# One rounding and one low-part instruction for the hidden values of both layers

### What is the reference?

```python
w = exp(weight_gen - max(weight_gen)); w = w / (sum(w) + 1e-9)
x = einsum("bshk,bskhg->bshg", w, windows_of_7(x)).reshape(8192, 192)

h = x @ w_in                                  # layer 1, 192 x 2048
P = a[0] + a[1] * h + a[2] * h**2 + a[3] * h**3
Q = 1 + abs(b[0]) * abs(h) + abs(b[1]) * h**2
x = (P / (Q + 1e-6)) @ w_out                  # 2048 x 192

h = x @ w_in2                                 # layer 2
y = (h * clip(h + 3, 0, 6) / 6) @ w_out2
```

### Which lines change?

One tile `work` now holds the buffers of layer 1's g (`neg_g`) and layer 2's (`gate`) at a fixed distance, and one tile `g_split` holds all high and low parts. Where both layers have a chunk, ScalarE rounds both with one instruction over two stretches of 512 columns, and GpSimd subtracts both with one. Layer 2's buffers are counted by layer 1's chunk (21 ahead), so that a pair has the same parity. The pairs of separate semaphores for high and low parts become one for each. The joint instruction stands where layer 1's stood on ScalarE, and where layer 2's stood (just ahead of layer 1's) on GpSimd. Where one layer alone has a chunk, a 512-column form is used. The core of the diff (renamed semaphores in the waits of layer 1's matmuls are left out):

```diff
@@ -90,17 +90,15 @@
         tail_slot = early_use("tail_slot", [P, 2, F])
         x2 = [[sb(f"x2_{n}{i}", [P, BLOCK], F32R) for n in ("hi", "lo", "tail_hi", "tail_lo")] for i in (0, 1)]
 
-        early = sb("early", [P, 7, BLOCK])
-        den = [early[:, i, :] for i in (0, 1)]
-        num = [early[:, 2 + i, :] for i in (0, 1)]
-        log_q = early[:, 4, :]
-        neg_g = [early[:, 5 + i, :] for i in (0, 1)]
         q_recip = sb("q_recip", [P, BLOCK])
-        g1_hi = [sb(f"g1_hi{i}", [P, BLOCK], F32R) for i in (0, 1)]
-        g1_lo = [sb(f"g1_lo{i}", [P, BLOCK], F32R) for i in (0, 1)]
-
-        late = sb("late", [P, 7 * BLOCK])
-        gate = [late[:, i * BLOCK:(i + 1) * BLOCK] for i in (0, 1)]
+        work = sb("work", [P, 14, BLOCK])
+        den = [work[:, i, :] for i in (0, 1)]
+        num = [work[:, 2 + i, :] for i in (0, 1)]
+        log_q = work[:, 4, :]
+        neg_g = [work[:, 5 + i, :] for i in (0, 1)]
+        gate = [work[:, 7 + i, :] for i in (0, 1)]
+        both_g = [work[:, 5 + i:8 + i:2, :] for i in (0, 1)]
+        late = work[:, 7:14, :].rearrange("p n t -> p (n t)")
         y_main = late[:, 2 * BLOCK:3 * BLOCK]
 
         y_tail = late[:, 4 * BLOCK:5 * BLOCK]
@@ -108,9 +106,16 @@
 
         x2_swapped = late[:, 5 * BLOCK:6 * BLOCK]
         x2_tail = late[:, 6 * BLOCK:7 * BLOCK]
-        out_rows = early_use("out_rows", [P, NW * D])
-        g2_hi = [sb(f"g2_hi{i}", [P, BLOCK], F32R) for i in (0, 1)]
-        g2_lo = [sb(f"g2_lo{i}", [P, BLOCK], F32R) for i in (0, 1)]
+        out_rows = early_use("out_rows", [P, 4 * BLOCK + NW * D])[:, 4 * BLOCK:4 * BLOCK + NW * D]
+
+
+        g_split = sb("g_split", [P, 8, BLOCK], F32R)
+        g1_hi = [g_split[:, i, :] for i in (0, 1)]
+        g1_lo = [g_split[:, 2 + i, :] for i in (0, 1)]
+        g2_hi = [g_split[:, 4 + i, :] for i in (0, 1)]
+        g2_lo = [g_split[:, 6 + i, :] for i in (0, 1)]
+        both_hi = [g_split[:, i:5 + i:4, :] for i in (0, 1)]
+        both_lo = [g_split[:, 2 + i:7 + i:4, :] for i in (0, 1)]
         ident_r = sb("ident_r", [P, P], F32R)
 
 
@@ -296,13 +299,14 @@
         OUT2_LAG = 3
         LN_LAG = 1
         EXP_LAG = 1
-        G1_HI_LAG = 2
         RELU_LAG = 1
-        G2_HI_LAG = 1
         M_LAG = 1
         G_LAG = 1
-        G1_LO_LAG = 4
-        G2_LO_LAG = 3
+
+
+        HI_LAG = 2
+        LO_LAG = 4
+        AHEAD = NC + SHIFT - 1
 
 
         X1_TAIL_HI = 12
@@ -665,24 +669,22 @@
                                         ALU.subtract).then_inc(x1_tail_lo_ready, 1)
 
             def segment(s):
-                def g1_rest(c):
-                    if has1(s, c, G1_LO_LAG):
-                        p = (c - G1_LO_LAG) % 2
-                        pool.wait_ge(g1_hi_ready, count(NC, s + 1, c - G1_LO_LAG + 1))
-                        if has1(s, c, G1_LO_LAG + 2):
-                            pool.wait_ge(acc1_added, count(NC, s + 1, c - G1_LO_LAG - 1))
-                        nc.gpsimd.tensor_tensor(g1_lo[p][:, :], neg_g[p], g1_hi[p][:, :].bitcast(F32),
-                                                ALU.subtract).then_inc(g1_lo_ready, 1)
-
-                def g2_rest(c):
-
-                    if has2(s, c, G2_LO_LAG) and has2(s, c + 1, G2_LO_LAG):
-                        p = (c - SHIFT - G2_LO_LAG) % 2
-                        pool.wait_ge(g2_hi_ready, count(NC, s, c - SHIFT - G2_LO_LAG + 1))
-                        if has2(s, c, G2_LO_LAG + 2):
-                            pool.wait_ge(acc2_added, count(NC, s, c - SHIFT - G2_LO_LAG - 1))
-                        nc.gpsimd.tensor_tensor(g2_lo[p][:, :], gate[p], g2_hi[p][:, :].bitcast(F32),
-                                                ALU.subtract).then_inc(g2_lo_ready, 1)
+                def g_rest(c):
+
+                    n1 = count(NC, s + 1, c - LO_LAG)
+                    n2 = n1 - AHEAD
+                    one, two = 0 <= n1 < CHUNKS, 0 <= n2 < CHUNKS - 1
+                    if not (one or two):
+                        return
+                    p = n1 % 2
+                    pool.wait_ge(g_hi_ready, n1 + 1)
+                    if one and n1 > 1:
+                        pool.wait_ge(acc1_added, n1 - 1)
+                    if two and n2 > 1:
+                        pool.wait_ge(acc2_added, n2 - 1)
+                    out, g, hi = (both_lo, both_g, both_hi) if one and two else (g1_lo, neg_g, g1_hi) if one else (
+                        g2_lo, gate, g2_hi)
+                    nc.gpsimd.tensor_tensor(out[p], g[p], hi[p].bitcast(F32), ALU.subtract).then_inc(g_lo_ready, 1)
 
                 def mixing(c):
                     if is_block(s + 2):
@@ -739,8 +741,7 @@
 
                 for c in range(NC):
                     add_result(c)
-                    g2_rest(c)
-                    g1_rest(c)
+                    g_rest(c)
                     x2_rest(c)
                     x2_sum(c)
                     mixing(c)
@@ -876,24 +877,25 @@
                     if has2(s, c, OUT2_LAG):
                         n = c - SHIFT - OUT2_LAG
                         p = n % NC
-                        pe.wait_ge(g2_hi_ready, count(NC, s, n + 1))
+                        pe.wait_ge(g_hi_ready, count(NC, s, n + 1) + AHEAD)
                         if p == 0 and has2(s, c, OUT2_LAG + NC):
 
                             pe.wait_ge(y_main_ready, count(1, s - 1, 1))
                             pe.wait_ge(y_part_ready, count(1, s - 1, 1))
                         if s - (n < 0) == 0 and p % 4 == 0:
                             pe.wait_ge(out_lo[1], 2 * (p // 4 + 1))
-                        second_main_hi(acc2, w_out[1], g2_hi[p % 2], p)
-                        second_tail_hi(acc2, w_out[1], g2_hi[p % 2], p)
+                        b = (n + AHEAD) % 2
+                        second_main_hi(acc2, w_out[1], g2_hi[b], p)
+                        second_tail_hi(acc2, w_out[1], g2_hi[b], p)
                         if count(NC, s, n) == CHUNKS - 1:
                             pe.wait_ge(last_g2_lo_ready, 1)
                         else:
-                            pe.wait_ge(g2_lo_ready, count(NC, s, n + 1))
+                            pe.wait_ge(g_lo_ready, count(NC, s, n + 1) + AHEAD)
                         if count(NC, s, n) == CHUNKS - 1:
-                            second_tail_lo(acc2, w_out[1], g2_lo[p % 2], p).then_inc(last_tail_added, 1)
+                            second_tail_lo(acc2, w_out[1], g2_lo[b], p).then_inc(last_tail_added, 1)
                         else:
-                            second_tail_lo(acc2, w_out[1], g2_lo[p % 2], p)
-                        second_main_lo(acc2, w_out[1], g2_lo[p % 2], p).then_inc(acc2_added, 1)
+                            second_tail_lo(acc2, w_out[1], g2_lo[b], p)
+                        second_main_lo(acc2, w_out[1], g2_lo[b], p).then_inc(acc2_added, 1)
 
                 def take_taps(c):
                     if s == -1:
@@ -1014,13 +1016,26 @@
                         act.wait_ge(log_ready, count(NC, s + 1, c - EXP_LAG + 1))
                         act.activation(h1_bank(s, c - EXP_LAG)[:, :], log_q, ACT.Exp, scale=-1.0).then_inc(recip_ready, 1)
 
-                def g1_round(c):
-                    if has1(s, c, G1_HI_LAG):
-                        p = (c - G1_HI_LAG) % 2
-                        act.wait_ge(g1_ready, count(NC, s + 1, c - G1_HI_LAG + 1))
-                        if has1(s, c, G1_HI_LAG + 2):
-                            act.wait_ge(acc1_added, count(NC, s + 1, c - G1_HI_LAG - 1))
-                        act.copy(g1_hi[p][:, :], neg_g[p]).then_inc(g1_hi_ready, 1)
+                def g_round(c):
+                    n1 = count(NC, s + 1, c - HI_LAG)
+                    n2 = n1 - AHEAD
+                    one, two = 0 <= n1 < CHUNKS, 0 <= n2 < CHUNKS
+                    if not (one or two):
+                        return
+                    p = n1 % 2
+                    if one:
+                        act.wait_ge(g1_ready, n1 + 1)
+                        if n1 > 1:
+                            act.wait_ge(acc1_added, n1 - 1)
+                    if two:
+                        act.wait_ge(g2_ready, n2 + 1)
+                        if n2 == 0:
+
+                            act.wait_ge(out_lo[1], 8)
+                        if n2 > 1:
+                            act.wait_ge(acc2_added, n2 - 1)
+                    out, g = (both_hi, both_g) if one and two else (g1_hi, neg_g) if one else (g2_hi, gate)
+                    act.copy(out[p], g[p]).then_inc(g_hi_ready, 1)
 
                 def gate_start(c):
                     if has2(s, c, RELU_LAG):
@@ -1030,20 +1045,9 @@
 
                             act.wait_ge(in_lo[1], 4)
                         if has2(s, c, RELU_LAG + 2):
-                            act.wait_ge(g2_lo_ready, count(NC, s, n - 1))
-                        act.activation(gate[n % 2], h2_bank(s, c - RELU_LAG)[:, :], ACT.Relu,
+                            act.wait_ge(g_lo_ready, count(NC, s, n - 1) + AHEAD)
```

(35 more changed lines are left out.)

### What does the profiler show before the change?

The page is one execution under the profiler, slowest core; times in us unless marked ns, Lnnn a source line. Parts: engine busy times, 40 slices in busy tenths (PEclk is TensorE's granted clock), DMA queues, the critical chain, the costliest instruction groups (busy, mean ns, idle before and its releaser), DMA issues.

```text
span 1236.8 us, 19336 instructions
## 1 busy us (share of the span) xinstructions
PE 1200.6 (97%) x5234; PEld 977.6 (79%) x5234; DVE 1166.7 (94%) x1878; ACT 1169.7 (95%) x2197; POOL 1130.1 (91%) x892
## 2 busy tenths in 40 slices
PE   6977999999999999999999999999999999999998
PEld 4644888888888888888888888888888888888876
DVE  8999999999999999999999999999999999999933
ACT  6899999999999999999999999999999999999954
POOL 7889999999999999999999999999998999966664
PEclk9999999999999999999999999999999999999999
DMA  8763241233223133321412333132333221010000
GB/s 198 177 144 67 51 87 39 55 73 88 60 56 78 39 75 73 73 60 48 94 45 61 73 81 67 44 74 57 68 73 73 61 52 44 14 22 23 5 22 18
DMA packets 64774, 80.79 MB, mean 65 GB/s; under 512 B 15832, under 2 KB 42200, under 8 KB 64408
## 3 DMA queue, kind: packets, MB, share of 16 engines
q1 hardware_dynamic: 63464, 77.59, 27.1%
q0 software_dynamic: 1200, 1.97, 1.3%
HBM read 57.49 MB, written 9.98 MB: 55 GB/s over the span
## 4 chain that ended last, share of the span: by engine, by line
PE 90%; DVE 4%; ACT 2%; issue 2%; POOL 1%; DMA 0%; DVEq 0%; ACTq 0%; POOLq 0%
PE h L757 9%; PE acc L774 9%; PE acc L764 9%; PE acc L771 9%; PE acc L768 9%; PE acc L765 9%; PE h L761 9%; PE h L758 9%; PE h L759 9%; PE h L760 9%; DVE early L1262 1%; DVE early L1256 0%; DVE early L1286 0%; ACT early L1009 0%; DVE q_recip L1270 0%
## 5 line engine op out<-in xcount | busy, mean ns | idle before, releaser
L684 POOL TENSOR_TENSOR g_lo<-late,g_hi 128x512 fp32r<-128x512 f32 x255 | 343.8, 1348 | 57.9 <-ACT g_hi L1046 39.5
L674 POOL TENSOR_TENSOR g_lo<-early,g_hi 128x512 fp32r<-128x512 f32 x256 | 345.5, 1350 | 4.4 <-ACT g_hi L1023 4.4
L757 PE MATMUL h<-x_hi,w_in_hi 128*128 128x512 f32 x511 | 202.5, 396 | 19.9 <-DVE early L1286 18.9
L1294 DVE SCALAR_TENSOR_TENSOR late<-late,h 128x512 f32<-128x512 f32 x256 | 174.9, 683 | 42.2 <-ACT late L1034 40.9
L764 PE MATMUL acc<-g_hi,w_out 128*128 128x512 f32 x512 | 200.9, 392 | 0.8 <-DVE x_lo L1300 0.7
L771 PE MATMUL acc<-g_lo,w_out 128*128 128x512 f32 x512 | 199.9, 391 | 1.4 <-POOL g_lo L674 1.4
L774 PE MATMUL acc<-g_lo,w_out 128*128 128x512 f32 x512 | 199.6, 390 | 1.2 <-POOL g_lo L674 1.2
L765 PE MATMUL acc<-g_hi,w_out 128*128 128x512 f32 x512 | 199.5, 390 | 0.0
L768 PE MATMUL acc<-g_hi,w_out 128*128 128x512 f32 x512 | 199.5, 390 | 0.0
L758 PE MATMUL h<-x_lo,w_in_hi 128*128 128x512 f32 x511 | 199.1, 390 | 0.0
L759 PE MATMUL h<-x_hi,w_in_lo 128*128 128x512 f32 x511 | 199.0, 389 | 0.0
(11 more groups left out here) (114 smaller groups left out, 2415.8 us busy)
## 6 DMA issues: line engine op xcount, KB each, us to landing
mix_w<-mix_weights SPq DMA_DIRECT2D x75, 192.0 KB
mix_w<-mix_weights SPq DMA_DIRECT2D x75, 144.0 KB
x_win<-in_x SPq DMA_DIRECT2D x15, 393.0 KB, 3.1
mix_w<-mix_weights SPq DMA_DIRECT2D x60, 96.0 KB
mix_w<-mix_weights SPq DMA_DIRECT2D x60, 72.0 KB
late<-late SPq DMA_DIRECT2D x32, 128.0 KB, 2.3
out_y<-late SPq DMA_DIRECT2D x16, 256.0 KB, 2.0
x_tail_hi<-tail_hi SPq DMA_DIRECT2D x60, 64.0 KB, 2.0
```

Of the source, the lines that this page charges most:

```text
L674: nc.gpsimd.tensor_tensor(g1_lo[p][:, :], neg_g[p], g1_hi[p][:, :].bitcast(F32), ALU.subtract).then_inc(g1_lo_ready, 1)
L684: nc.gpsimd.tensor_tensor(g2_lo[p][:, :], gate[p], g2_hi[p][:, :].bitcast(F32), ALU.subtract).then_inc(g2_lo_ready, 1)
L757: pe.matmul(out[:, :], w_hi[:, cols], hi[:, :], start=True, stop=False)
```

### What were the times without the change?

| what | value |
|---|---|
| time, median of 3 | 1238.94 us |
| span of the profiled execution | 1236.8 us |
| TensorE busy | 1200.6 us (97%) |
| VectorE busy | 1166.7 us (94%) |
| ScalarE busy | 1169.7 us (95%) |
| GpSimd busy | 1130.1 us (91%) |
| rounding of g, layer 2 (L1046) | 256 of 629 ns mean |
| rounding of g, both layers, 200 to 900 us | 630 ns mean (layer 1), 629 ns (layer 2) |
| low part, layer 1 (L674) | 256 of 1350 ns mean |
| low part, layer 2 (L684) | 255 of 1348 ns mean |

### What was expected?

The prediction took TensorE, busy throughout the steady stage, to bound the kernel. Minus 1 us in the fill plus 0 to 1 us for latency gave 1238.6 us, range 1236.0 to 1242.5.

### Faster or slower?

About level: a run takes 0.31% more time than it did.

| | before | changed |
|---|---|---|
| time, median | 1239.05 us (6 runs, 1238.7 to 1241.1) | 1243.51 us (6 runs, 1242.35 to 1244.75) |
| ratio, 95% interval | | 1.0031 [1.0021, 1.0042] |
| span of the profiled execution | 1236.8 us | 1240.9 us (its own time 1242.75 us) |
| ScalarE busy | 1169.7 us | 1149.1 us |
| GpSimd busy | 1130.1 us | 1099.9 us |

What follows compares the result with a forecast made beforehand.

Steps and rivals of the forecast that it cites:

- What ScalarE saves is off the path, TensorE is full.: Steady stage, 200 to 900 us: TensorE is busy all 700.00 us, so savings on ScalarE or GpSimd cannot end it earlier.
- 0.1 to 0.2 us saved per chunk and engine: Chunks with both layers: one instruction start less on ScalarE and on GpSimd, estimated to save 0.1 to 0.2 us each.
- Latency costs 0 to 1 us.: Steady stage: layer 2's low part comes later, leaving about 0.9 us of slack; occasional TensorE stalls cost 0 to 1 us.
- About 1 us back in the fill.: Fill, 110 to 130 us: TensorE idles 2.0 and 0.7 us with both layers running; about 1 us at most comes back.
- The strongest way to the slow side: the joint low part holds the matmuls in 16 blocks, 1244 us.: Layer 2's output matmuls held 0.3 to 0.4 us per block, no fill gain: about 1244 us; slower by over 0.2%: 0.18.

### Why was the prediction wrong?

The forecast was 1238.6 us (1236.0 to 1242.5) with the most weight on no change; measured was 1243.51 us, ratio 1.0031 [1.0021, 1.0042].

**The main cause.** ScalarE's joint rounding waits for the buffers of both layers. Layer 1's is released by TensorE's last output matmul of the step, and the 0.5 us of rounding for layer 2 that used to run ahead of this event now run behind it. Before, ScalarE's next operation started 0.62 us after that matmul's end at the earliest; in the changed kernel 1.03 us. With two separate roundings, and nothing added but this wait ahead of the first, the kernel took 1243.01 us (ratio 1.0022). With both joint instructions kept, and the wait moved to the last matmul that reads the buffer, two matmuls earlier, it took 1239.71 us (ratio 0.9998), and the next operation again started as little as 0.58 us after that matmul's end. That wait is the cause: once it ends earlier, length and place of the joint instructions cost nothing that can be measured. Why the wait alone gives 0.22% and the joint forms 0.31 to 0.38% is not settled; the intervals overlap.

**"What ScalarE saves is off the path, TensorE is full."** Right as far as the runs go: even with the wait shortened and both joint instructions kept, 1239.71 us is no gain. The estimate of 0.1 to 0.2 us saved per chunk and engine about holds: on ScalarE the operation behind the rounding starts 0.96 us after it (606.41 to 607.37) instead of 1.04 us after two roundings in a row, on GpSimd a pair went from 2.51 (608.13 to 610.64) to 2.36 us (604.39 to 606.75). But "off the path" was read in one direction only. How the wait costs time is read from the traces: ScalarE, with 1.7% of idle time in the stage, keeps up with the extra work of some steps by running early in the steps before them, and the wait cuts that lead by 0.4 us. In the median step it costs nothing. But in the step in which ScalarE also copies layer 1's result, the operation behind the copies started 2.0 us after TensorE's last output matmul instead of 1.6; VectorE waited 0.46 us for the copy, and 12 us later TensorE's weight load waited 0.52 us for VectorE. Whether VectorE's own extra work in these steps (maxima of the mixing weights) has a part in it was not tested. TensorE did 13 matmuls fewer between 200 and 900 us, 2.9 us.

**"Latency costs 0 to 1 us."** This is the step that failed. The prediction followed the joint low part on GpSimd and asked when its result is needed. It never asked what each joint instruction has to wait for before it starts. The joint low part, the one that was feared, cost nothing by itself: with only it joined the kernel took 1239.31 us (ratio 0.9994 [0.9985, 1.0003]). The joint rounding, which the prediction did not examine, cost it all: with only it joined, 1244.70 us (ratio 1.0038). TensorE's weight loads do wait for the joint low part in the changed kernel (1.7 us, 200 to 900 us), but only together with the late rounding: in that stretch the wait is absent both when only the low part is joined and when the release is early.

**"About 1 us back in the fill."** Nothing came back: TensorE was busy 8.00 and 9.31 us in the two stretches of 10 us, against 7.98 and 9.33.

**"The strongest way to the slow side: the joint low part holds the matmuls in 16 blocks, 1244 us."** The time was near, partly by luck. Such stalls exist, but five from 200 to 900 us, by 0.18 us each in matmul starts, not one of 0.3 to 0.4 in each of the about ten blocks; that is 0.9 of the 3.2 us by which TensorE's matmuls start late there. The rest is at the hidden banks, by the late rounding, and with the rounding left separate the joint low part holds nothing.

**A wait holds all that stands behind it on the engine.** With the wait put ahead of two separate roundings, the absolute value behind them, which does not need it, started 1.08 us after the end of the matmul waited for. The Trainium skill, "TensorE: Matmul & The Clock Gate", in the section on the array's 16 parts, says of the other engines' queues that they are strictly first in, first out for ScalarE and VectorE. By that rule a wait at one instruction holds all behind it, whatever they depend on. The trace agrees.

**What joining can save.** On GpSimd 1024 columns took 2.42 us and 512 took 1.30, a difference of 1.12. So joining two can save only what is fixed per instruction, here 0.15 us from start to start. The Trainium skill, "GPSIMD Engine Reference", section 3.1, gives about 2.6 cycles per element for an operation with two inputs, and its model a clock of 1.2 GHz; from these an estimate of 1.11 us for 512 more columns follows. The trace agrees.

### What carries over to other kernels?

Before two instructions become one, write down what each waits for and what runs between the two events: the joint one starts at the later, and all that used to be done before it moves behind. If it must be joined, release the buffer at its last reader and not at the end of the whole group. Compare the earliest starts behind a wait, not only the typical ones: a lost lead shows there first. And judge a full engine by how many instructions it completes in a stretch, not by its busy share.

### What did the hardware show that was not expected?

TensorE's busy time hid the loss: 1000.00 against 999.57 us of 1000, with 4408 against 4392 matmuls, because a matmul is recorded 0.39 us long and its successor starts after 0.227.

Order on a nearly full engine counted for much more here than a saved start: exchanging two neighbours on ScalarE, the joint rounding and the absolute value, took the kernel from 1243.5 to 1388.9 us, since ScalarE and VectorE then waited for each other in turn, in a loop of 5.05 us where a step has 4.53 us.
